# Dense stage of an attention and expert kernel: token chunks of 512 across batches in place of halves of 288

**Profiler page.** The page is one execution under the profiler, slowest core; times in us unless marked ns, Lnnn a source line. Parts: engine busy times, 40 slices in busy tenths (PEclk is TensorE's granted clock), DMA queues, the critical chain, the costliest instruction groups (busy, mean ns, idle before and its releaser), DMA issues.

```text
span 1061.6 us, 20037 instructions
## 1 busy us (share of the span) xinstructions
PE 992.3 (93%) x6812; PEld 903.2 (85%) x6812; DVE 485.1 (46%) x1322; ACT 446.4 (42%) x1154; POOL 152.9 (14%) x145
## 2 busy tenths in 40 slices
PE   7999999999988999999999999999878889889896
PEld 4787787878776899999999999999877878778785
DVE  5666666666657752211211221211255564655642
ACT  5666666666655451111111111111236555464552
POOL 4323324242320000000000000000132011020000
PEclk8999999999999999999999999999977989889888
DMA  8544443444300253000000000000000001111111
GB/s 201 125 106 118 111 122 92 116 102 111 90 12 27 88 164 81 2 1 1 1 2 0 0 0 0 0 0 0 0 23 23 23 23 41 27 32 36 44 41 49
DMA packets 90530, 54.08 MB, mean 51 GB/s; under 512 B 67280, under 2 KB 75472, under 8 KB 90480
## 3 DMA queue, kind: packets, MB, share of 16 engines
q1 hardware_dynamic: 89280, 53.13, 19.5%
q10 hardware_dynamic: 1200, 0.30, 0.1%
HBM read 34.46 MB, written 4.79 MB: 37 GB/s over the span
## 4 chain that ended last, share of the span: by engine, by line
PE 85%; DVE 5%; issue 5%; ACT 2%; POOL 1%; DMA 1%; SPq 0%; DVEq 0%; POOLq 0%; ACTq 0%
PE slot L744 10%; PE slot L746 10%; PE slot L745 10%; PE ptp L788 7%; PE ptp L744 7%; PE ptp L745 7%; PE ptp L746 7%; PE slot L768 5%; PE O L744 4%; PE O L745 4%; PE O L746 4%; PE slot L769 4%; PE slot L873 3%; PE slot L839 2%; DMA KX<-QK 1%
## 5 line engine op out<-in xcount | busy, mean ns | idle before, releaser
L1094 ACT ACTIVATE Pb<-biased,row_min 64x576 f32<-64x576 f32 (+4 forms) x240 | 145.3, 605 | 161.6 <-DVE row_min L1359 159.7
L1538 DVE SCALAR_TENSOR_TENSOR hlo<-ptp,hhi 128x288 fp32r<-128x288 f32 x128 | 58.5, 457 | 283.7 <-ACT hhi L1237 283.5
L1237 ACT ACTIVATE hhi<-ptp 128x288 fp32r<-128x288 f32 x128 | 52.6, 411 | 315.7 <-PE ptp L746 315.7
L744 PE MATMUL slot<-hhi,w2hi 128*128 128x288 f32 x512 | 151.0, 295 | 0.5 <-DVE hlo L1538 0.5
L744 PE MATMUL ptp<-uhi,w1hi 128*128 128x288 f32 x512 | 151.4, 296 | 0.0
L745 PE MATMUL ptp<-ulo,w1hi 128*128 128x288 f32 x512 | 151.2, 295 | 0.0
L746 PE MATMUL slot<-hhi,w2lo 128*128 128x288 f32 x512 | 150.7, 294 | 0.0
L745 PE MATMUL slot<-hlo,w2hi 128*128 128x288 f32 x512 | 150.6, 294 | 0.0
L746 PE MATMUL ptp<-uhi,w1lo 128*128 128x288 f32 x512 | 150.5, 294 | 0.0
L788 PE MATMUL ptp<-identf,Pb 128*128 128x128 f32 (+1 forms) x720 | 116.8, 272 | 22.1 <-issue 19.7
L1359 DVE CUSTOM_DVE_ANT_0 biased<-slot,ncum 64x576 f32<-64x576 f32 (+4 forms) x160 | 86.5, 541 | 106.1 <-PE slot L772 88.0
(11 more groups left out here) (163 smaller groups left out, 1888.3 us busy)
## 6 DMA issues: line engine op xcount, KB each, us to landing
KX<-QK SPq DMA_DIRECT2D x48, 288.0 KB, 4.0
ncum<-neg_cum SPq DMA_DIRECT2D x32, 288.0 KB, 3.9
qkn<-in_q SPq DMA_DIRECT2D x32, 128.0 KB, 2.9
vn<-in_v SPq DMA_DIRECT2D x32, 128.0 KB, 3.9
w1raw<-in_moe_w_ch SPq DMA_DIRECT2D x16, 256.0 KB, 2.7
w2raw<-in_moe_w_ch SPq DMA_DIRECT2D x16, 256.0 KB, 2.9
out<-osb SPq DMA_DIRECT2D x16, 256.0 KB, 2.0
qkn<-in_k SPq DMA_DIRECT2D x30, 128.0 KB, 2.5
```

What stands on the lines that cost most here:

```text
L744: pe.matmul(out_ap, a[0], b[0], start=first, stop=False)
L1094: act.activation(Pb[i][0:w, 0:n], biased[0:w, m % 2, 0:n], ACT.Exp, bias=row_min[0:w, m % 10:m % 10 + 1], scale=-1.0, accum_out=row_sum[u] ...
L1237: act.activation(hhi[f % 2][:, :], hidden_bank(f), ACT.Relu).then_inc(h_hi, 1)
L1538: dve.scalar_tensor_tensor(out=hlo[f % 2][:, :], in0=hidden_bank(f), scalar=0.0, in1=hhi[f % 2][:, :], op0=ALU.max, op1=ALU.subtract).then ...
```

**Old kernel.**

| quantity | value |
|---|---|
| median of 3 runs | 1058.1 us (1058.07 to 1063.31) |
| profiled execution, its own time | 1063.74 us |
| span of the profiled execution | 1061.6 us |
| mean granted TensorE clock | 0.955 |
| busy share of TensorE matmul / weight load | 93% / 85% |
| busy share of VectorE / ScalarE | 46% / 42% |
| first and last matmul of the dense stage start at | 355.4 us / 765.6 us |
| chain that ended last: TensorE / VectorE / issue | 85% / 5% / 5% |

**Computes.**

```python
def _moe_ref(x, U, V, w_ch1, w_ch2):          # x: 4 x 576 x 512
    xt = x.transpose(0, 2, 1)
    h = xt @ U @ V
    u = x + h.transpose(0, 2, 1)
    ch = np.maximum(u @ w_ch1, 0.0) @ w_ch2   # 512 -> 2048 -> 512
    return (u + ch).astype(np.float32)
```

**Patch.** The tokens of all batches are taken in one row of 2304, in chunks of 512 (the last has 256). A chunk that spans two batches is read from `xT` in two pieces. There is one input buffer (`uhi`, `ulo`) instead of two, filled in two parts of two channel tiles each. `inputs` of the next chunk stands behind the last tile of this one, `residual` behind that, and the last `share` of a chunk stands before the next chunk's first `hidden`. The order at the opening stays: the first input split, the weights and the mixing stand where they stood. The hardware loops over batches are written out.

```diff
-    uhi = [sb(f"uhi{i}", [P, DT, HALF], F32R) for i in range(2)]
-    ulo = [sb(f"ulo{i}", [P, DT, HALF], F32R) for i in range(2)]
-    hhi = [sb(f"hhi{i}", [P, HALF], F32R) for i in range(2)]
-    hlo = [sb(f"hlo{i}", [P, HALF], F32R) for i in range(2)]
+
+    CHUNK = 512
+    chunks = [(lo, min(lo + CHUNK, B * S)) for lo in range(0, B * S, CHUNK)]
+    uhi = sb("uhi", [P, DT, CHUNK], F32R)
+    ulo = sb("ulo", [P, DT, CHUNK], F32R)
+    hhi = [sb(f"hhi{i}", [P, CHUNK], F32R) for i in range(2)]
+    hlo = [sb(f"hlo{i}", [P, CHUNK], F32R) for i in range(2)]
...
+        U_PARTS = [slice(0, DT // 2), slice(DT // 2, DT)]
+        def chunk_width(c):
+            return chunks[c][1] - chunks[c][0]
+        def chunk_pieces(c):
+            lo, hi = chunks[c]
+            return [(b, max(lo, b * S) - b * S, min(hi, (b + 1) * S) - b * S, max(lo, b * S) - lo)
+                    for b in range(B) if max(lo, b * S) < min(hi, (b + 1) * S)]
+        def hidden_bank(c, f):
+            return ptp[(B + f) % 2][:, 0:chunk_width(c)]
...
-            def hidden(b, half, f):
-                c32 = 16 * half + f
-                if f == 0:
-                    pe.wait_ge(u_hi, at(half + 1, 2, b))
-                    pe.wait_ge(u_lo, at(half + 1, 2, b))
-                if isinstance(b, int) and b == 0 and half == 0:
+            def hidden(c, f):
+                m, n = FT * c + f, chunk_width(c)
+                if c == 0:
                     pe.wait_ge(wf_hi, f + 1)
                     pe.wait_ge(wf_lo, f + 1)
                     if f == 0:
                         pe.wait_ge(t_lo, B - 1)
-                if exists(b, c32 - 2):
-                    pe.wait_ge(h_lo, at(c32 - 1, 32, b))
+                if m >= 2:
+                    pe.wait_ge(h_lo, m - 1)
                 for j in range(DT):
-                    last = product(pe, hidden_bank(f), (w1hi[:, f, j, :], w1lo[:, f, j, :]),
-                                   (uhi[half][:, j, :], ulo[half][:, j, :]), j == 0, j == DT - 1)
+                    if f == 0 and j % (DT // 2) == 0:
+                        pe.wait_ge(u_lo, 2 * c + 1 + j // (DT // 2))
+                    last = product(pe, hidden_bank(c, f), (w1hi[:, f, j, :], w1lo[:, f, j, :]),
+                                   (uhi[:, j, 0:n], ulo[:, j, 0:n]), j == 0, j == DT - 1)
                 last.then_inc(h_done, 1)
-            def share(b, m):
-                if not exists(b, m - 1):
-                    return
-                f = (m - 1) % FT
-                pe.wait_ge(h_lo, at(m, 32, b))
+            def share(c, f):
+                n = chunk_width(c)
+                pe.wait_ge(h_lo, FT * c + f + 1)
                 for j in range(DT):
-                    if f == 0 and exists(b, m - 1 - FT):
-                        pe.wait_ge(ch_add, at(DT * ((m - 1) // FT - 1) + j + 1, 2 * DT, b))
-                    last = product(pe, chs[j], (w2hi[:, f, j * P:(j + 1) * P], w2lo[:, f, j * P:(j + 1) * P]),
-                                   (hhi[f % 2][:, :], hlo[f % 2][:, :]), f == 0, f == FT - 1)
+                    if f == 0 and c:
+                        pe.wait_ge(ch_add, DT * (c - 1) + j + 1)
+                    last = product(pe, banks[j][:, 0:n], (w2hi[:, f, j * P:(j + 1) * P], w2lo[:, f, j * P:(j + 1) * P]),
+                                   (hhi[f % 2][:, 0:n], hlo[f % 2][:, 0:n]), f == 0, f == FT - 1)
                 last.then_inc(g_done, 1)
...
+            for c in range(NC):
+                for f in range(FT):
+                    hidden(c, f)
+                    if c == 0 and f < DT:
+                        mixed(LAST_MIXED + 2 * f)
+                        mixed(LAST_MIXED + 2 * f + 1)
+                    if f:
+                        share(c, f - 1)
+                share(c, FT - 1)
...
-            def inputs(b, half):
-                if isinstance(b, int) and b == 0 and half == 0:
-                    act.wait_ge(h_add, 2 * DT)
-                if isinstance(b, int) and b == 1 and half == 0:
-                    act.wait_ge(h_add, 2 * DT * B)
-                if exists(b, half - 2):
-                    act.wait_ge(h_done, at(FT * (half - 1), 2 * FT, b))
-                act.activation(uhi[half][:, :, :],
-                               xTv[:, bass.ds(at(0, DT, b), DT), half * HALF:(half + 1) * HALF],
-                               ACT.Copy).then_inc(u_hi, 1)
+            def inputs(c):
+                act.wait_ge(h_add, 2 * DT * (1 if c == 0 else B))
+                if c:
+                    act.wait_ge(h_done, FT * c)
+                for js in U_PARTS:
+                    for b, lo, hi, to in chunk_pieces(c):
+                        last = act.activation(uhi[:, js, to:to + hi - lo],
+                                              xTv[:, b * DT + js.start:b * DT + js.stop, lo:hi], ACT.Copy)
+                    last.then_inc(u_hi, 1)
...
...
+            def relu(c, f):
+                m, n = FT * c + f, chunk_width(c)
+                act.wait_ge(h_done, m + 1)
+                if m >= 2:
+                    act.wait_ge(g_done, m - 1)
+                act.activation(hhi[f % 2][:, 0:n], hidden_bank(c, f), ACT.Relu).then_inc(h_hi, 1)
+            for c in range(NC):
+                for f in range(FT):
+                    if c == 0 and f + 2 < FT:
+                        weights(f + 2)
+                    relu(c, f)
+                if c + 1 < NC:
+                    inputs(c + 1)
...
-            def inputs(b, half):
-                dve.wait_ge(u_hi, at(half + 1, 2, b))
-                dve.tensor_tensor(ulo[half][:, :, :],
-                                  xTv[:, bass.ds(at(0, DT, b), DT), half * HALF:(half + 1) * HALF],
-                                  uhi[half][:, :, :], ALU.subtract).then_inc(u_lo, 1)
+            def inputs(c):
+                for n, js in enumerate(U_PARTS):
+                    dve.wait_ge(u_hi, 2 * c + n + 1)
+                    for b, lo, hi, to in chunk_pieces(c):
+                        last = dve.tensor_tensor(ulo[:, js, to:to + hi - lo],
+                                                 xTv[:, b * DT + js.start:b * DT + js.stop, lo:hi],
+                                                 uhi[:, js, to:to + hi - lo], ALU.subtract)
+                    last.then_inc(u_lo, 1)
...
-            def residual(b, half):
-                dve.wait_ge(g_done, at(FT * (half + 1), 2 * FT, b))
+            def relu(c, f):
+                n = chunk_width(c)
+                dve.wait_ge(h_hi, FT * c + f + 1)
+                dve.scalar_tensor_tensor(out=hlo[f % 2][:, 0:n], in0=hidden_bank(c, f), scalar=0.0,
+                                         in1=hhi[f % 2][:, 0:n], op0=ALU.max, op1=ALU.subtract).then_inc(h_lo, 1)
+            def residual(c):
+                dve.wait_ge(g_done, FT * (c + 1))
                 for j in range(DT):
-                    x = xTv[:, bass.ds(at(j, DT, b), 1), half * HALF:(half + 1) * HALF]
-                    dve.tensor_tensor(x, chs[j].rearrange("p (a n) -> p a n", a=1), x, ALU.add).then_inc(ch_add, 1)
...
+                    for b, lo, hi, to in chunk_pieces(c):
+                        x = xTv[:, b * DT + j, lo:hi]
+                        last = dve.tensor_tensor(x, banks[j][:, to:to + hi - lo], x, ALU.add)
+                    last.then_inc(ch_add, 1)
+            for c in range(NC):
+                for f in range(FT):
+                    if c == 0 and f < DT:
+                        add_mixed(LAST_MIXED + 2 * f)
+                        add_mixed(LAST_MIXED + 2 * f + 1)
+                    if c == 0 and f + 2 < FT:
+                        weights(f + 2)
+                    relu(c, f)
+                if c + 1 < NC:
+                    inputs(c + 1)
+                residual(c)
```

More of the change, by code:

```diff
@@ L380, in attention_moe_experts_kernel @@
         LAST_MIXED = 2 * DT * (B - 1)
-        def hidden_bank(f):
-            return ptp[(B + f) % 2][:, 0:HALF]
+        NC = len(chunks)
+        U_PARTS = [slice(0, DT // 2), slice(DT // 2, DT)]
[7 more added lines that the diff above has]
+            return ptp[(B + f) % 2][:, 0:chunk_width(c)]
         def barrier(e):
@@ L702, in _ @@
             barrier(pool)
-            pool.wait_ge(g_done, 2 * FT * B)
+            pool.wait_ge(g_done, FT * NC)
             pool.memset(x2hi[:, :, S:SP_].bitcast(F32), 0.0)
@@ L952, in _ @@
                             mixed((b - 1) * 2 * DT + n)
-            chs = [slot[0][:, 0, 0:HALF], slot[0][:, 1, 0:HALF], slot[1][:, 0, 0:HALF], slot[1][:, 1, 0:HALF]]
-            def hidden(b, half, f):
-                c32 = 16 * half + f
-                if f == 0:
-                    pe.wait_ge(u_hi, at(half + 1, 2, b))
-                    pe.wait_ge(u_lo, at(half + 1, 2, b))
-                if isinstance(b, int) and b == 0 and half == 0:
+            def hidden(c, f):
+                m, n = FT * c + f, chunk_width(c)
+                if c == 0:
                     pe.wait_ge(wf_hi, f + 1)
@@ L989, in share @@
                 last.then_inc(g_done, 1)
```

(21 more changed lines are left out.)

**Forecast.** TensorE's matmul intervals bound the dense stage: 408.6 us before, 402 us after (356.4 + 45.7), 6.5 us less. With 1.0 us for the opening and about 1 us at the last chunk, net 4.5 us: 1052.5 us, 1043 to 1060.

**Effect.** New time over old: 0.985, so faster.

The kernel after the change takes 1043.06 us (median of four runs, 1041.02 to 1052.82), beside 1060.31 us before (four runs, 1058.07 to 1063.31). The ratio is 0.985, 95% interval 0.980 to 0.990: faster by 11 to 21 us.

A forecast was written before the change was run, and what follows sets the result against it.

The forecast's parts named there:

- What bounds the stage: In the dense stage TensorE sets the time without gaps; the matmul-to-matmul interval counts, not the modelled 0.29 us.
- The 512-column interval: Dense-stage matmuls of 512 columns would take 0.232 us each, as in the opening; 1536 of them 356.4 us.
- The opening, sized at 1.0 us: VectorE's first input split grows from 1152 to 2048 elements a lane and TensorE waits behind it: 1.0 us added.
- The boundaries: At chunk boundaries the new split hides behind two shares; only at the last, short chunk residual additions cost about 1 us.
- The way to the other side: Dense-stage interval 0.236 us saves nothing; single input buffer opens 1 us at each of four boundaries: 1063 us; slower, chance 0.11.

**Why the forecast had the direction and too small a size.**

The main cause of the outcome: each dense matmul costs a fixed part of about 13 ns beside its columns, and the change makes 1152 fewer of them. By the measured intervals (0.1329 us for 288 columns, 0.2267 for 512, 0.1200 for 256) that is 408.3 us before and 394.2 after, 14.1 us less. With the chunk set back to 288 and all else of the change kept, the dense stage took 410.1 us (410.2 before the change) and the kernel 1063.08 us beside 1061.48 for the kernel before; with 512 it took 1048.04 us on the same chip, 15.0 us less. The dense stage itself is 12.5 and 13.4 us shorter in the two profiles, and the sum closes: 14.1 us from the matmuls and 0.2 us from a shorter wait for a low half (0.3 us in place of 0.5), less a stretch at the lower clock behind the opening, which costs 1.8 us in the first profile and 0.9 us in the second. In every run each matmul has a weight load of its own, so the runs do not tell whether the fixed part belongs to the matmul or to its load.

- *What bounds the stage.* Right. The forecast took TensorE's interval from start to start, not the modelled duration of a row. The modelled rows grew from 0.29 to 0.39 us, a ratio of 1.34 where the real intervals grew by 1.71.
- *The 512-column interval.* This step failed. The forecast took 0.232 us from 512-column matmuls in the opening, and so 5.6 ns for each matmul dropped and 6.5 us of gain; the dense stage runs them at 0.2267 us, with a fixed part of 13.3 ns and 14.1 us of gain. It had said that the opening might hold its matmuls up and that 5 ns of interval are worth 7.7 us; that is nearly the miss. The wider spacing goes with the place, not with the operands: after the change the dense stage's own matmuls show it too, in the timeline just behind the opening:

```profile
358.66 0.39 PE L760 MATMUL ptp<-uhi,w1hi 128*128 128x512 f32 x1
...
360.97 0.39 PE L761 MATMUL ptp<-ulo,w1hi 128*128 128x512 f32 x1
```

Ten intervals take 2.31 us, 0.231 each, while the same form takes 0.2267 us eighty microseconds later. What holds them up there was not tried.
- *The opening, sized at 1.0 us.* The wait was right, in mechanism and in size: VectorE's larger first split makes TensorE wait 1.84 us in place of 0.94 for the additions that stand behind it, 0.9 us more. What came behind it was not in the forecast. In both profiles with 512 the granted clock then falls to its lower level for some microseconds, which costs 1.8 us of the dense stage in the first and 0.9 us in the second. In the four profiles where that wait was shorter (0.94 us before; 0.70, 1.12 and 0.57 us with chunks of 288, 384 and 256) the clock stays at 1.00 there. That the longer wait causes the fall is the likely reading, but a 512 kernel with a shorter wait was not run.
- *The boundaries.* Right that the one input buffer costs nothing: no wait for it appears. At the short last chunk TensorE waits 0.3 us for a low half, not 1 us. The residual additions ahead of it, in eight pieces, took 2.74 us, as this row of the timeline after shows, where 3.3 were forecast:

```profile
705.26 2.74 DVE L1546 TENSOR_TENSOR xT<-slot,xT 128x192 f32<-128x192 f32 x8 [2.92 <-PE slot L762]
```

- *The way to the other side.* The forecast's path to a slower kernel needed an interval proportional to the columns, 0.236 us. Chunks of 384 at 0.1733 us, where proportion would give 0.177, rule that out.
- *What is not the change's.* The first profiled spans differ by 23.3 us; 10.8 of these lie outside the dense stage. In a second profile of the changed kernel the last stage took 292.6 us in place of 286.7, and in the kernel with chunks of 288, which has as many matmuls as before, 291.3 in place of 296.0. This part moves from run to run, with granted clocks of 0.955 to 0.968 over the span. The ratio of 0.985 is some 16 us; its interval reaches down to 11 us, and the 13 us of the dense stage lie inside it. In the later runs on one chip the medians differ by 13.4 us (1061.48 and 1048.04), no more than the dense stage. Whether the last 2 or 3 us of the first runs are chance was not settled.
- *The number.* The forecast was 1052.5 us, 1043 to 1060, and the first median, 1043.06 us, stands at its very edge. The forecast had named the 512-column interval as its doubt, worth 7.7 us, and its range has room for that. That the first median fell as low as the edge was probably chance in part, for the dense stage alone gives 1060.31 - 13 = 1047 us; the later 1048.04 us is close to that.

**What to carry to other kernels.**

When TensorE is the bound and its stream has no gaps, count matmuls: at equal columns each one dropped was worth about 12 ns here (14.1 us over 1152), and of the four widths run (256, 288, 384, 512 columns) the widest won, although it leaves a short last chunk. Take the fixed part from two widths in the same steady stage, as intervals over dozens of matmuls; a few intervals from another stage misjudged the gain by more than half (6.5 us in place of 14.1), because the fixed part is the small difference of two large numbers. When a wider tile makes one engine's opening piece longer, look at the wait that it opens and at the granted clock behind it.

**What the runs showed of the hardware.**

- The interval of float32r matmuls, each with its own 128 x 128 weight load, was 0.1200, 0.1733 and 0.2267 us for 256, 384 and 512 columns: 13.3 ns and 0.417 ns a column in all three. With 288 columns it was 0.1329 us, 0.4 ns below that line; why was not looked into.
- A wait of TensorE of 1.84 us in an opening that had small gaps already was followed in both profiles by several microseconds at the lower granted clock; waits of 0.57 to 1.12 us at the same place, in four profiles, were not.
- The same code behind the dense stage took between 286.7 and 296.0 us from one profile to the next.
